# Attention, MLP and expert layer on one core: a softmax placed ahead of a Silu, key sums placed elsewhere, ranks by two products, and list pads issued from two queues

## The chip, the cores and the metric

The kernel runs on one core of one Trainium2 chip. The metric is the time of one execution on the device, in microseconds (us), as the median of several runs. The reader needs five engines of the core: TensorE (PE in the rows; its weight loads are PEld), VectorE (DVE), ScalarE (ACT), GpSimd (POOL) and SyncE (SP), each with its own queue of instructions that it takes strictly in order. An engine waits for another by a semaphore.

## The reference

```
# attention over pooled keys: 8 batches, 8 heads, 576 queries, head size 64, pool 8
k_p, v_p = means of 8 rows of k, v                       # 72 keys a head
attn = softmax(scale * q @ k_p^T) ; out = attn @ v_p
# x: 4608 tokens x 512
x = (silu(x @ w_in)) @ w_out                             # 512 -> 2048 -> 512
# expert layer, 8 experts of 512 -> 1024 -> 512
skip = x @ w_skip ; logits = x @ w_gate                  # only tokens with skip > 0
e = argmax(logits) ; gate = softmax(logits)[e]
out = x + gate * (relu(x @ w1[e]) @ w2[e])               # else out = x
```

Each product of the MLP and of the experts is done in three passes, over a high part (rounded to fp32r) and a low part (the rest) of both operands: high by high, high by low, low by high.

## The kernel before

**Stages.** Everything is one program. Pass A goes over 12 blocks of 384 tokens (`b`) and the first 6 of 16 chunks of the hidden dimension (`f`); between its products stands the attention of the batches that come next. Pass B goes over the same 12 blocks with the other 10 chunks, and beside it the tokens of the block before get their dots with `w_skip` and `w_gate` (27 a block on VectorE), their expert (`choose`), and their place in that expert's list in HBM (`rank` on TensorE, `find_place` on VectorE, `scatter` on GpSimd). Then all engines meet at the end of a block of code, and the experts' loop starts in a second one, from the lists.

**What sets the order.** The order on each engine is written out by hand. In the first block of pass A (`b == 0`) each engine has a function `opening(p)`, with `p` from 0 to 23, four values a chunk. TensorE's sequence in chunk `f` is: `up(f)` channels 0 and 1 (six products into bank `p_h`), `opening(4f)`, `up(f)` channels 2 and 3, `opening(4f+1)`, two thirds of `down(f-2)` (products into `p_y`), `opening(4f+2)`, the last third, `opening(4f+3)`. ScalarE does `opening(4f)`, `opening(4f+1)`, `silu(f)` (high part and full value of the hidden chunk), `opening(4f+2)`, two `high_weight`, `opening(4f+3)`. VectorE has `low_g(f)` where ScalarE has `silu(f)`. Ahead of the first block each engine has a straight list of calls for batch 0.

**The attention pieces.** `fold_keys(n, half)` on VectorE (L1147, L1149, L1152) adds the 8 rows of each pool, for half the heads of batch `n`; `fold_values` is the same on GpSimd (L1461 to L1466), and `fold_second_keys` (L1472 to L1477) does one half of batch 1's keys there. TensorE's `transpose_keys` (L567) and ScalarE's `block_keys` (L906, L907) make `k_blk` from them. A query tile (five a batch) goes through `transpose_q` (L575), `copy_qT` (L913), `scores` (L589), `shift` (maximum and subtraction on VectorE, L1171 and L1174), `exp` (L919), `invert` (sums and reciprocals, L1181 to L1186), `normalise` (GpSimd, L1483), `transpose_probs` (L598), `copy_pT` (L928) and, with others, `values` (L614). `high_x` (L942) and `low_x` (L1192) split the result. `scores` of batch 0 and 1 cannot use their bank before the `shift` of two calls earlier, and `up(0)` cannot start before `shift(0, 3, 1)`, which reads `p_h`.

**The ranks.** `rank(b)` multiplies the mask of 384 tokens by 8 experts (three tiles of 128) with the strictly triangular matrix `before` for the rank inside a tile, and adds, with the matrix `ones`, the counts of the tiles ahead; the fourth group of 8 columns is the total, by a mask tile of zeros.

**The end of the first code block.** SP issues `pad(e)`: 128 empty rows behind the list of expert `e`, whose end it reads from `ends`. Four pads stand ahead of the load of the first tile (`e_rows`, L556), four behind it.

Of the kernel before, what the change touches and what calls it, by code (L numbers as in the profile page):

```python
# [8 lines left out]
ALU = mybir.AluOpType  # L9
# [3 lines left out]
P = 128  # L13
# [131 lines left out]
def network(nc, q, k, v, w_in, w_out, w_skip, w_gate, w1, w2, out):  # L145
# [73 lines left out]
    mask = route_mem.put("mask", [P, BJ + 1, NE])  # L219
# [38 lines left out]
    with ExitStack() as ctx:  # L258
# [21 lines left out]
        with ExitStack() as banks:  # L280
# [34 lines left out]
            ends_ready, pad_turn, padded, bounds_chain = sem("ends_ready"), sem("pad_turn"), sem("padded"), sem("bounds_chain")  # L315
# [23 lines left out]
            FIRST_ORDER = tuple(FIRST_AT.values()) + (7,)  # L339

# [3 lines left out]
            def _(sp):  # L344
# [200 lines left out]

                def pad(e):
                    end = sp.value_load(ends[0:1, e:e + 1], min_val=e * REGION, max_val=e * REGION + TOKENS)
                    return sp.dma_start(lists[bass.ds(end, P), :], pad_row[:])
# [8 lines left out]
                for e in range(4, NE):  # L557
                    pad(e).then_inc(padded, 16)

            @block.tensor  # L560
            def _(pe):
# [56 lines left out]
                def opening(p):  # L618
# [280 lines left out]
            def _(act):  # L899
# [182 lines left out]
                exp(0, 3)  # L1082
                for b in range(NB):
                    for f in range(FA):
                        tau, p0 = third_at(b, f)
                        if b == 0:
# [4 lines left out]
                            if f < 4:  # L1091
                                high_weight(2 * f + 4)
# [747 lines left out]
```

## Time and profile before

| | |
|---|---|
| runs | 1416.92, 1415.17, 1416.29 us: median 1416.29 |
| the profiled execution | 1416.13 us, of which the span is 1414.3 |
| TensorE | 1342.0 us busy, 95% of the span, mean granted clock 0.979 |
| VectorE, ScalarE, GpSimd | 51%, 36%, 17% busy |
| span by stage | batch 0's attention to 39.9, first block of pass A to 103, pass A to about 495, pass B to 1020, routes and pads to 1040, experts to 1414 |

A span is read from its bound: TensorE is busy in nearly all of it, so what counts is each stretch in which it is idle or runs at the lower of its two clocks, and each product that it need not do. The granted clock is 1.00 at 2.4 GHz and 0.50 at 1.2 GHz.

### The profile page before, as it was taken

What the parts mean: (1) busy time and instruction counts of PE and PEld (TensorE: products, weight loads), DVE (VectorE), ACT (ScalarE), POOL (GpSimd) and SP (SyncE); (2) the same over time, 40 slices, a digit from 0 to 9 for tenths busy, and PEclk for the clock granted to TensorE, in tenths of its full rate; (3) what the DMA queues carried; (4) which work ended last, traced back from release to release, by engine and by line L of the source; (5) the groups of instructions that cost most, each with busy time, mean ns of one, the idle gap of its engine ahead of it and who ended that gap; (6) DMA issues with size and microseconds to landing.
All of it is one profiled execution on the core that took longest, in us unless ns stands there. A gap on an engine that the chain in (4) does not pass through costs nothing. (4 is left out here: it accounts for less than half of the span.)

```text
span 1414.3 us, 20482 instructions
## 1 busy us (share of the span) xinstructions
PE 1342.0 (95%) x7136; PEld 1160.1 (82%) x7136; DVE 727.3 (51%) x1717; ACT 503.3 (36%) x960; POOL 238.9 (17%) x214
## 2 busy tenths in 40 slices
PE   4779999999999999999999999999958999999997
PEld 3668888888888899999999999999846888888776
DVE  7556465454541136555765556755758222222843
ACT  3545455454553331122211111212437222222733
POOL 5544453322410100000000000000010000000000
PEclk9789999999999999999999999999969999999999
DMA  8536646534411382321022321221468211111721
GB/s 222 140 96 176 159 124 172 144 116 128 128 68 68 124 307 69 113 101 57 34 90 101 112 91 38 88 93 68 145 211 318 79 38 45 44 38 45 266 93 40
DMA packets 136033, 162.23 MB, mean 115 GB/s; under 512 B 45042, under 2 KB 90098, under 8 KB 135952
## 3 DMA queue, kind: packets, MB, share of 16 engines
q1 hardware_dynamic: 130832, 148.99, 33.4%
q0 software_dynamic: 5120, 12.19, 2.3%
q8 instruction: 48, 0.79, 0.2%
q14 instruction: 33, 0.27, 0.1%
HBM read 109.05 MB, written 56.98 MB: 117 GB/s over the span
## 5 line engine op out<-in xcount | busy, mean ns | idle before, releaser
L1197 DVE TENSOR_TENSOR g_lo<-g_full,g_hi 128x384 fp32r<-128x384 f32 x192 | 118.2, 616 | 297.2 <-ACT g_hi L1042 297.2
L747 PE MATMUL p_h<-x_hi,win_hi 128*128 128x384 f32 x768 | 266.2, 347 | 0.8 <-issue 0.8
L747 PE MATMUL p_h<-x_hi,win_lo 128*128 128x384 f32 x768 | 260.0, 339 | 0.0
L747 PE MATMUL p_h<-x_lo,win_hi 128*128 128x384 f32 x768 | 259.1, 337 | 0.0
L1040 ACT ACTIVATE g_full<-p_h 128x384 f32<-128x384 f32 x192 | 94.0, 490 | 423.1 <-PE p_h L747 422.9
L777 PE MATMUL p_y<-wout_hi,g_hi 128*128 128x512 f32 x576 | 231.9, 403 | 0.0
L777 PE MATMUL p_y<-wout_hi,g_lo 128*128 128x512 f32 x576 | 228.0, 396 | 0.0
L777 PE MATMUL p_y<-wout_lo,g_hi 128*128 128x512 f32 x576 | 226.9, 394 | 0.0
L1289 DVE CUSTOM_DVE_ANT_0 product<-rows,w_score 128x512 f32<-128x512 f32 x297 | 186.6, 685 | 0.0
L1693 PE MATMUL pe_y<-e,hT 128*128 128x512 f32 x672 | 170.1, 402 | 4.7 <-DVE hT L1774 4.7
L1682 PE MATMUL pe_h<-e,exT 128*128 128x512 f32 x672 | 169.8, 402 | 1.5 <-DVE exT L1759 1.5
L747 PEld LDWEIGHTS p_h<-x_hi,win_hi 128*128 128x128 f32 x768 | 145.6, 190 | 10.1 <-issue 4.2
L747 PEld LDWEIGHTS p_h<-x_lo,win_hi 128*128 128x128 f32 x768 | 145.5, 190 | 5.8
L1682 PEld LDWEIGHTS pe_h<-e,exT 128*128 128x128 f32 x672 | 126.1, 191 | 29.5 <-issue 1.9
L1693 PEld LDWEIGHTS pe_y<-e,hT 128*128 128x128 f32 x672 | 122.4, 189 | 30.5 <-DVE result L1766 5.9
L747 PEld LDWEIGHTS p_h<-x_hi,win_lo 128*128 128x128 f32 x768 | 145.1, 189 | 0.0
L777 PEld LDWEIGHTS p_y<-wout_hi,g_lo 128*128 128x128 f32 x576 | 108.2, 188 | 24.1
L777 PEld LDWEIGHTS p_y<-wout_hi,g_hi 128*128 128x128 f32 x576 | 108.5, 188 | 19.8 <-issue 3.1
L777 PEld LDWEIGHTS p_y<-wout_lo,g_hi 128*128 128x128 f32 x576 | 108.5, 188 | 17.6
L1525 POOL DMA_INDIRECT lists<-rows,place_i x36 | 35.9, 998 | 496.1 <-DVE place_i L1330 448.6
L1774 DVE TENSOR_TENSOR hT<-pe_hT,hT 128x512 fp32r<-128x512 f32 x56 | 38.6, 690 | 115.5 <-ACT hT L1726 115.5
L1042 ACT ACTIVATE g_hi<-p_h 128x384 fp32r<-128x384 f32 x192 | 93.8, 488 | 0.0
(165 smaller groups left out, 1455.2 us busy)
## 6 DMA issues: line engine op xcount, KB each, us to landing
e_raw<-in_moe_w SPq DMA_DIRECT2D x64, 512.0 KB, 5.0
xT_hi<-x_hi SPq DMA_DIRECT2D x24, 384.0 KB, 3.4
xT_lo<-x_lo SPq DMA_DIRECT2D x24, 384.0 KB, 4.5
y_half<-y_sb SPq DMA_DIRECT2D x12, 768.0 KB, 4.9
x_hi<-xT_hi SPq DMA_DIRECT2D x12, 768.0 KB, 6.0
x_lo<-xT_lo SPq DMA_DIRECT2D x12, 768.0 KB, 7.5
rows<-y_half SPq DMA_DIRECT2D x12, 768.0 KB, 4.5
out<-rows SPq DMA_DIRECT2D x12, 768.0 KB, 3.5
```

What stands on the lines that cost most here:

```text
L747: last = nc.tensor.matmul(p_h[s % 2][:, 0:BT], win[pw][:, slot, ch * P:(ch + 1) * P], x[px][:, ch, cols], start=ch == 0 and i == 0, stop=c ...
L777: last = nc.tensor.matmul(p_y[:, j, :], g[s % G_RING][pg][:, j * P:(j + 1) * P], wout[pw][:, slot_of(f), :], start=f == first_f and i == 0 ...
L1040: nc.scalar.activation(g_full[s % 2][:], p_h[s % 2][:, 0:BT], ACT.Silu)
L1042: nc.scalar.activation(g[s % G_RING][0][:], p_h[s % 2][:, 0:BT], ACT.Silu).then_inc(g_hi_done, 1)
L1197: nc.vector.tensor_tensor(g[s % G_RING][1][:], g_full[s % 2][:], g[s % G_RING][0][:].bitcast(F32), ALU.subtract).then_inc(g_lo_done, 1)
L1289: nc.vector.tensor_tensor_reduce(out=product[:, i % 2, :], in0=rows[b % 2][:, j, 0:DM], in1=w_score[:, n, :], scale=1.0, scalar=0.0, op0=A ...
L1525: nc.gpsimd.indirect_dma_start(out=lists[:, :], out_offset=bass.IndirectOffsetOnAxis(place_i[:, j:j + 1], 0), in_=rows[b % 2][:, j, :], in ...
L1682: last = nc.tensor.matmul(p_h[:, half, :], exT[px][:, ch, :], w1_p(e, pw, ch, half), start=n == 0, stop=n == 3 * DC - 1)
L1693: last = nc.tensor.matmul(p_y[:], hT[ph][:, f, :], w2_p(e, pw, f), start=half == 0 and n == 0, stop=half == 1 and n == 11)
L1774: nc.vector.tensor_tensor(hT[1][:, half * 4:half * 4 + 4, :], p_hT[:, half], hT[0][:, half * 4:half * 4 + 4, :].bitcast(F32), ALU.subtract ...
```

## The change

Seven edits of the order or of the instructions:

1. On VectorE `fold_keys(1, 1)` stands behind the four `low_x` of the first two thirds and one `shift`, not ahead of them; `fold_keys(2, 0)` is moved from `opening(11)` to `opening(5)`, ahead of `low_g(1)`, and `fold_keys(2, 1)` from `opening(16)` to `opening(13)`, ahead of `low_g(3)`.
2. The softmax of tile 4 of batch 0 (`exp(0, 4)`) and `block_keys(1)` stand ahead of `silu(0)` on ScalarE; before, `exp(0, 4)` stood with two others between `silu(2)` and `silu(3)`. `invert(0, 4)`, `normalise(0, 4)`, `transpose_probs(0, 4)` and `copy_pT(0, 4)` follow it forward.
3. The splits of the weights (`high_weight`, `low_weight`) go one chunk earlier: pieces 4 and 5 ahead of the first block.
4. On GpSimd `fold_values(1, 0)` goes from chunk 2 to chunk 0, `fold_values(1, 1)` from 3 to 1.
5. `rank` is two products over all 24 columns, one with `before` and one with `ones`, side by side in `p_t`.
6. `find_place` adds the tile counts on VectorE: two instructions more for the routes and two more for the base.
7. SP issues pads 0 to 2, ScalarE pads 3 to 7, behind its last `take_high` and a wait for `ends_ready`.

```diff
@@ one function for both queues
+            def pad(eng, e):
+                end = eng.value_load(ends[0:1, e:e + 1], ...)
+                return eng.dma_start(lists[bass.ds(end, P), :], pad_row[:])
@@ sync
-                pad(0).then_inc(first_padded, 16)
-                for e in range(1, 4):
-                    pad(e).then_inc(padded, 16)
+                pad(sp, 0).then_inc(first_padded, 16)
+                for e in range(1, 3):
+                    pad(sp, e).then_inc(padded, 16)
                 sp.wait_ge(first_padded, 16)
                 sp.wait_ge(y_stored, 16 * NB)
                 sp.wait_ge(scattered, 16 * BJ * NB)
                 sp.dma_start(e_rows[:], lists[0:P, :]).then_inc(e_rows_in, 16)
-                for e in range(4, NE):
-                    pad(e).then_inc(padded, 16)
@@ tensor: opening
                     if p in (8, 9):
                         scores(1, 1, p - 8)
+                        transpose_probs(0, 4, p - 8)
...
                         scores(1, 3, p - 12)
-                        transpose_probs(0, 4, p - 12)
@@ tensor: rank
-                    nc.tensor.matmul(p_t[:, 0:(BJ + 1) * NE], before[:], mask[:].rearrange("p j e -> p (j e)"), start=True, stop=False)
-                    for j in range(BJ):
-                        for i in range(j + 1, BJ + 1):
-                            last = nc.tensor.matmul(p_t[:, i * NE:(i + 1) * NE], ones[:], mask[:, j, :], start=False,
-                                                    stop=j == BJ - 1)
+                    for i, lhsT in enumerate((before, ones)):
+                        last = nc.tensor.matmul(p_t[:, i * BJ * NE:(i + 1) * BJ * NE], lhsT[:],
+                                                mask[:].rearrange("p j e -> p (j e)"), start=True, stop=True)
@@ scalar: opening
-                    if p == 2:
+                    if p == 1:
                         block_keys(1)
+                        exp(0, 4)
...
-                        exp(0, 4)
                         exp(1, 0)
                         exp(1, 1)
-                    if p in (12, 13):
-                        copy_pT(0, 4, p - 12)
+                    if p in (8, 9):
+                        copy_pT(0, 4, p - 8)
@@ scalar: behind the pieces of expert 1
+                act.wait_ge(ends_ready, 1)
+                act.sem_inc(act_pad_turn, 1)
+                for e in range(3, NE):
+                    pad(act, e).then_inc(padded, 16)
@@ vector: opening
-                    if p == 0:
-                        invert(0, 3)
-                    if p in (4, 5):
-                        shift(1, 0, p - 4)
+                    if p in (0, 1):
+                        invert(0, 3 + p)
+                    if p in (1, 5):
+                        shift(1, 0, p // 5)
+                    if p == 5:
+                        fold_keys(2, 0)
...
-                    if p == 11:
-                        invert(0, 4)
-                        fold_keys(2, 0)
...
+                    if p == 13:
+                        fold_keys(2, 1)
...
-                    if p == 16:
-                        fold_keys(2, 1)
@@ vector: ahead of the first block
-                fold_keys(1, 1)
                 low_x(0, 0)
                 low_x(0, 1)
                 shift(0, 3, 0)
                 low_x(1, 0)
                 low_x(1, 1)
+                fold_keys(1, 1)
                 shift(0, 3, 1)
@@ vector: find_place
                     step(nc.vector.tensor_tensor(route[:], rank, base..., ALU.add))
+                    for j in range(1, BJ):
+                        step(nc.vector.tensor_tensor(route[:, j:BJ, :], route[:, j:BJ, :], tile_sum[:, j - 1, :]..., ALU.add))
...
-                    step(nc.vector.tensor_tensor(base[:], p_t[:, BJ * NE:(BJ + 1) * NE], base[:], ALU.add))
+                    for j in range(BJ):
+                        step(nc.vector.tensor_tensor(base[:], tile_sum[:, j, :], base[:], ALU.add))
@@ gpsimd: opening
                         normalise(0, 3)
-                        low_weight(4)
-                        low_weight(5)
+                        normalise(0, 4)
+                        fold_values(1, 0)
+                    if f in (0, 1, 2):
+                        low_weight(2 * f + 6)
+                        low_weight(2 * f + 7)
                     if f == 1:
-                        low_weight(6)
-                        low_weight(7)
+                        fold_values(1, 1)
```

ScalarE around `silu(0)` (`g_full_76` and `g_hi`), before; `qT_82<-p_x` is `copy_qT(1, 0)`, `probs_92` the softmax of tile 4, `probsT` is `copy_pT`:

```order
L913 ACTIVATE qT_82<-p_x 128x512
L1040 ACT_TABLE_LOAD
L1040 ACTIVATE g_full_76<-p_h 128x384
L1042 ACTIVATE g_hi<-p_h 128x384
L906 ACTIVATE k_blk<-p_x 64x4x72
L907 ACTIVATE k_blk<-p_x 64x4x72
L959 ACTIVATE win_hi<-y_sb 128x512
L959 ACTIVATE wout_hi<-w_raw_104 128x512
L913 ACTIVATE qT_81<-p_x 128x512
L1040 ACTIVATE g_full_77<-p_h 128x384
L1042 ACTIVATE g_hi<-p_h 128x384
```

and now:

```order
L955 ACTIVATE win_hi<-y_sb 128x512
L955 ACTIVATE wout_hi<-w_raw_104 128x512
L909 ACTIVATE qT_82<-p_x 128x512
L902 ACTIVATE k_blk<-p_x 64x4x72
L903 ACTIVATE k_blk<-p_x 64x4x72
L915 ACTIVATE probs_92<-probs_92 128x576
L1036 ACT_TABLE_LOAD
L1036 ACTIVATE g_full_76<-p_h 128x384
L1038 ACTIVATE g_hi<-p_h 128x384
L955 ACTIVATE win_hi<-w_raw_105 128x512
L955 ACTIVATE wout_hi<-y_sb 128x512
L909 ACTIVATE qT_81<-p_x 128x512
```

The blocked keys and the exponential now stand ahead of the table load that Silu needs, and there is still one such load here. Weight pieces 4 and 5 stand ahead of all of it, and pieces 6 and 7 where 4 and 5 stood.

VectorE from `low_g(0)` (`g_full_76`) to `low_g(1)` (`g_full_77`), before; `probs_93` is written by `shift(1, 0)`:

```order
L1197 TENSOR_TENSOR g_lo<-g_full_76,g_hi 128x384
L1171 TENSOR_REDUCE top<-p_s 128x4
L1174 TENSOR_TENSOR probs_93<-p_s,top 128x288
L1171 TENSOR_REDUCE top<-p_s 128x4
L1174 TENSOR_TENSOR probs_93<-p_s,top 128x288
L1197 TENSOR_TENSOR g_lo<-g_full_77,g_hi 128x384
```

and now, where the rows on `raw` and `k_sum` are `fold_keys(2, 0)`:

```order
L1183 TENSOR_REDUCE total<-probs_92 128x8
L1185 TENSOR_SCALAR total<-total 128x8
L1188 RECIPROCAL inv_98<-total 128x8
L1173 TENSOR_REDUCE top<-p_s 128x4
L1176 TENSOR_TENSOR probs_93<-p_s,top 128x288
L1199 TENSOR_TENSOR g_lo<-g_full_76,g_hi 128x384
L1173 TENSOR_REDUCE top<-p_s 128x4
L1176 TENSOR_TENSOR probs_93<-p_s,top 128x288
L1149 TENSOR_TENSOR raw<-raw 72x4x256
L1151 TENSOR_TENSOR raw<-raw 72x4x128
L1154 TENSOR_TENSOR k_sum<-raw 72x256
L1199 TENSOR_TENSOR g_lo<-g_full_77,g_hi 128x384
```

`invert(0, 4)` (the three rows that end in `inv_98`) stands ahead of `shift(1, 0, 0)`, and a fold of batch 2's keys between `shift(1, 0, 1)` and `low_g(1)`.

TensorE at a rank of pass B, between the last `up` product and the first `down` product of a chunk, before:

```order
L747 MATMUL p_h<-x_hi,win_lo 128x384
L788 MATMUL p_t<-mask,before 128x32
L791 MATMUL p_t<-mask,ones 128x8 x6
L777 MATMUL p_y<-wout_hi,g_hi 128x512
```

and now (each row stands for two instructions of the trace, the two halves of an fp32 product):

```order
L745 MATMUL p_h<-x_hi,win_lo 128x384
L787 MATMUL p_t<-mask,before 128x24
L787 MATMUL p_t<-mask,ones 128x24
L775 MATMUL p_y<-wout_hi,g_hi 128x512
```

Six narrow products with `ones` became one, and both products have 24 columns.

## Rows read from the trace of the kernel before

**Rows 1.** Waits of TensorE: waited for, us in total, times, longest.

```profile
PE pe_xT L1663 <- PEq L280: 14.7, 1, 14.7
...
PE p_t L598 <- POOL probs L1483: 8.3, 3, 5.8
```

**Rows 2.** Stretches: busy us of PE, PEld, DVE, ACT, POOL, then clock, DMA share, GB/s.

```profile
67.00:72.00 5.00, 5.00 (x23) 4.81 (x22) 0.95 (x5) 1.01 (x3) 1.15 (x1) 0.56 0.94 255
...
85.00:100.00 15.00, 13.87 (x79) 10.91 (x78) 5.74 (x11) 10.37 (x18) 3.71 (x3) 0.89 0.25 63
...
560.00:1010.00 450.00, 450.00 (x2327) 409.56 (x2326) 274.44 (x869) 95.64 (x212) 31.50 (x32) 1.00 0.22 79
```

**Rows 3.** TensorE's timeline, opening: start, us, instruction, count, idle before and releaser.

```profile
34.98 1.55 PE L614 MATMUL p_x<-probsT,v_sum 72*64 72x192 f32 x8 [5.27 <-DVE x_lo L1192]
...
39.89 0.66 PE L747 MATMUL p_h<-x_hi,win_hi 128*128 128x384 f32 x1 [0.82 <-issue]
...
46.57 0.66 PE L575 MATMUL p_x<-ident,q_rows 128*128 128x128 f32 x4 [0.60 <-ACT k_blk L907]
...
50.79 0.60 PE L598 MATMUL p_t<-ident,probs 128*72 128x128 f32 x4 [0.77 <-ACT probsT L928]
...
54.52 0.73 PE L589 MATMUL p_s<-k_blk,qT 128*128 128x144 f32 x4
...
66.62 1.07 PE L598 MATMUL p_t<-ident,probs 128*72 128x128 f32 x4 [5.79 <-POOL probs L1483]
...
76.17 0.73 PE L589 MATMUL p_s<-k_blk,qT 128*128 128x144 f32 x4 [0.67 <-DVE probs L1174]
...
84.34 0.44 PE L567 MATMUL p_x<-ident,k_sum 72*128 72x72 f32 x4 [3.47 <-DVE k_sum L1152]
```

**Rows 4.** VectorE's timeline, opening.

```profile
9.38 1.22 DVE L1147 TENSOR_TENSOR raw_first<-raw_first 72x1024 f32<-72x1024 f32 x1 [0.76 <-DMA raw_first<-in_k]
...
27.94 2.28 DVE L1147 TENSOR_TENSOR raw_first<-raw_first 72x1024 f32<-72x1024 f32 x1
...
33.00 1.37 DVE L1152 TENSOR_TENSOR k_sum<-raw_first 72x256 f32<-72x256 f32 x1
```

**Rows 5.** GpSimd's timeline, opening.

```profile
32.50 1.59 POOL L1474 TENSOR_TENSOR raw_first<-raw_first 72x512 f32<-72x512 f32 x1
```

**Rows 6.** ScalarE's timeline, opening.

```profile
43.65 1.28 ACT L1040 ACT_TABLE_LOAD   x1
```

**Rows 7.** TensorE's timeline at one rank of pass B.

```profile
570.08 1.49 PE L791 MATMUL p_t<-mask,ones 128*128 128x8 f32 x12
...
571.42 0.47 PE L777 MATMUL p_y<-wout_hi,g_hi 128*128 128x512 f32 x1
```

**Rows 8.** VectorE's timeline behind the same rank.

```profile
571.82 0.18 DVE L1328 TENSOR_TENSOR route<-route,mask 128x24 f32<-128x24 f32 x1
...
576.87 0.56 DVE L1197 TENSOR_TENSOR g_lo<-g_full,g_hi 128x384 fp32r<-128x384 f32 x1 [4.38 <-ACT g_hi L1042]
```

**Rows 9.** TensorE's timeline at the last rank.

```profile
1022.99 2.71 PE L791 MATMUL p_t<-mask,ones 128*128 128x8 f32 x12
```

**Rows 10.** SP's timeline at the end of the first code block.

```profile
1027.95 4.18 SPq L548 DMA_DIRECT2D lists<-pad_row  x4
...
1034.36 0.34 SPq L556 DMA_DIRECT2D e_rows<-lists  x1
...
1035.46 3.98 SPq L548 DMA_DIRECT2D lists<-pad_row  x4
```

**Rows 11.** VectorE's timeline, same place.

```profile
1031.86 3.49 DVE L278 TENSOR_TENSOR e<-e_raw,e 128x1024 fp32r<-128x1024 f32 x3
```

**Rows 12.** ScalarE's timeline, same place.

```profile
1025.34 1.06 ACT L275 ACTIVATE e<-e_raw 128x1024 fp32r<-128x1024 f32 x1 [3.04 <-DMA e_raw<-in_moe_w]
```

**Rows 13.** DMA issues: count, KB each, us from issue to landing.

```profile
e_rows<-lists SPq DMA_DIRECT2D x30, 264.0 KB, 2.7
...
lists<-pad_row SPq DMA_DIRECT2D x8, 264.0 KB, 2.2
```

More of the change, by code:

```diff
@@ L218, in network @@
     route = route_mem.put("route", [P, BJ, NE])
-    mask = route_mem.put("mask", [P, BJ + 1, NE])
+    mask = route_mem.put("mask", [P, BJ, NE])
     best = route_mem.put("best", [P, BJ])
@@ L314, in network @@
             score_copied, first_padded = sem("score_copied"), sem("first_padded")
-            ends_ready, pad_turn, padded, bounds_chain = sem("ends_ready"), sem("pad_turn"), sem("padded"), sem("bounds_chain")
+            ends_ready, pad_turn, act_pad_turn, padded, bounds_chain = sem("ends_ready"), sem("pad_turn"), sem("act_pad_turn"), sem("padded"), sem("bounds_chain")
             LAST = step_b(NB - 1, FB - 1)
@@ L339, in network @@
             FIRST_ORDER = tuple(FIRST_AT.values()) + (7,)
+            def pad(eng, e):
+                end = eng.value_load(ends[0:1, e:e + 1], min_val=e * REGION, max_val=e * REGION + TOKENS)
+                return eng.dma_start(lists[bass.ds(end, P), :], pad_row[:])
             block = banks.enter_context(nc.Block())
@@ L1082, in _ @@
                 exp(0, 3)
+                high_weight(4)
+                high_weight(5)
                 for b in range(NB):
@@ L1090, in _ @@
                             opening(4 * f + 2)
-                            if f < 4:
-                                high_weight(2 * f + 4)
-                                high_weight(2 * f + 5)
+                            if f < 3:
+                                high_weight(2 * f + 6)
+                                high_weight(2 * f + 7)
                             opening(4 * f + 3)
@@ L1326, in find_place @@
                     rank = p_t[:, 0:BJ * NE].rearrange("p (j e) -> p j e", e=NE)
+                    tile_sum = p_t[:, BJ * NE:2 * BJ * NE].rearrange("p (j e) -> p j e", e=NE)
                     step(nc.vector.tensor_tensor(route[:], rank, base[:].unsqueeze(1).to_broadcast([P, BJ, NE]), ALU.add))
-                    step(nc.vector.tensor_tensor(route[:], route[:], mask[:, 0:BJ, :], ALU.mult))
+                    for j in range(1, BJ):
+                        step(nc.vector.tensor_tensor(route[:, j:BJ, :], route[:, j:BJ, :],
+                                                     tile_sum[:, j - 1, :].unsqueeze(1).to_broadcast([P, BJ - j, NE]), ALU.add))
+                    step(nc.vector.tensor_tensor(route[:], route[:], mask[:], ALU.mult))
                     step(nc.vector.tensor_reduce(place[:], route[:], AX.X, ALU.add))
                     nc.vector.tensor_tensor(place_i[:], place[:], active[:], ALU.add).then_inc(place_ready, 1)
-                    step(nc.vector.tensor_tensor(base[:], p_t[:, BJ * NE:(BJ + 1) * NE], base[:], ALU.add))
+                    for j in range(BJ):
+                        step(nc.vector.tensor_tensor(base[:], tile_sum[:, j, :], base[:], ALU.add))
                     if b == NB - 1:
@@ L1533, in opening @@
                         normalise(0, 3)
-                        low_weight(4)
-                        low_weight(5)
-                    if f == 1:
-                        low_weight(6)
-                        low_weight(7)
-                    if f == 2:
-                        fold_values(1, 0)
-                        low_weight(8)
-                        low_weight(9)
-                        normalise(0, 4)
+                        normalise(0, 4)
[3 more added lines that the diff above has]
+                        low_weight(2 * f + 7)
+                    if f == 1:
+                        fold_values(1, 1)
                     if f == 3:
@@ L1546, in opening @@
                         normalise(1, 1)
-                        low_weight(10)
-                        low_weight(11)
-                        fold_values(1, 1)
                     if f == 4:
@@ L1563, in _ @@
                 fold_second_keys()
-                low_weight(2)
-                low_weight(3)
+                for i in range(2, 6):
+                    low_weight(i)
                 for b in range(NB):
```

6 lines of the change are left out of this document (1 added, 5 removed).

## The prediction, as it was made

> **What bounds the kernel.** I read the waits of TensorE first. They are few: 14.7 us ahead of the first transpose of the experts and 8.3 us in three waits for normalised probabilities are the longest [rows 1]. In pass B there is none: TensorE is busy 450.00 of 450 us at full clock, while VectorE has 274 us of work and ScalarE 96 [rows 2]. So in pass B each product taken out of TensorE's queue shortens the span, and the other engines' work costs nothing while it fits their idle time. Next I read TensorE's timeline in the opening, where most waits are: 5.27 us up to 34.98, 0.60 at 46.57, 0.77 at 50.79, 5.79 at 66.62, 3.47 at 84.34 [rows 3]. Each long idle stretch is paid twice. Four transposes took 0.60 us at 50.79 and 1.07 us at 66.62, right behind the wait [rows 3]; the granted clock was 0.56 from 67 to 72 and 0.89 from 85 to 100, that is 4.4 us and 3.3 us at half speed, worth 2.2 and 1.7 us [rows 2]. Last I read the end of the first code block: TensorE idles 14.7 us, and SP's last pad is issued at 1039.44, when VectorE has long ended (1035.35) [rows 10, 11].
>
> **Ranks in pass B.** The 12 instructions with `ones` took from 570.08 to 571.42, 1.34 us or 0.112 us each, whatever their 8 columns [rows 7]. Two of them stay, with 24 columns, so 10 go: 1.12 us a rank. Eleven ranks lie in pass B, where TensorE is the bound: 12.3 us. Could 24 columns cost more? If the two kept took twice as long, the saving would be 0.9 us a rank, 9.9 us in all. VectorE gets four more short steps a block; one step is about 0.22 us from start to start (the row at 571.82 is one, busy 0.18) [rows 8], so 0.9 us. They end ahead of `low_g` of the next chunk, which follows an idle time of 4.38 us [rows 8], so I cost them at nothing. Without that cover they would cost 0.9 us a block, 9.7 us.
>
> **The end of the first code block.** At the last rank nothing covers the products: 12 of them took 2.71 us, 0.226 us each at the low clock [rows 9]. Ten fewer bring the routes 2.26 us forward. Two added steps give 0.43 us of it back before the places are known (1.8 us earlier), and two more before the ends are (1.4 us earlier). Now follow each queue. VectorE: its last low parts end at 1031.86 + 3.49 = 1035.35 [rows 11], so 1033.9. SP: three pads, then the load of the first tile, which waited for the scatters until 1034.36 [rows 10] and so goes at 1032.5; it ends at 1032.9. ScalarE: its last copy ends at 1026.40 [rows 12], the ends are ready before that, the first pad follows some 0.8 us later (as 1035.46 follows 1034.70 on SP), and five pads at 1.22 us apart (four took 3.98 us with their gaps [rows 10]) end at 1032.4. So VectorE ends last, at about 1033.9, and not SP at 1035.46 + 3.98 = 1039.44. The first tile lands 1032.5 + 2.7 = 1035.2 (2.7 us is what this load takes, 2.2 us a pad [rows 13]), just behind the code block's end of 1034.4. TensorE, whose wait ended at 1040.36, starts at 1035.2: 5.2 us. Bounds: if ScalarE needs twice SP's time for a pad, its queue ends at 1038.4 and the gain is 1 us; if the load lands early, 5.7 us.
>
> The Trainium skill (DMA: Bandwidth & Descriptors, Issuing engines are not separate DMA queues) says that issuing from several engines only saves the sequencer's time of issuing, and that this is usually small beside the transfer. Here the row is against its last half: eight issues took 4.18 + 3.98 us, one transfer 2.2 us [rows 10, 13]. By the page the edit would bring next to nothing, by the row 5 us; I go by the row.
>
> **The opening, first wait.** VectorE started `fold_keys(1, 1)` at 27.94 and ended it at 34.37 [rows 4]; `low_x(0, 0)`, for which TensorE waited, stood behind it. With the fold moved, `low_x(0, 0)` follows its high part at 28.8 and TensorE goes on at 29.7 without a wait. But the fold now stands ahead of `shift(0, 3, 1)`, on which `up(0)` hangs. It starts when the fourth `low_x` is done, at about 32.5, and its length depends on GpSimd. Alone its first add took 1.22 us (at 9.38), beside GpSimd 2.28 us, the third 1.37 us [rows 4]. The two engines take turns: GpSimd's add started at 32.50, while VectorE's second ran until 32.97, and took 1.59 us; VectorE's third then ended only behind it [rows 4, 5]. So alone the fold needs 2.4 us, fully beside GpSimd 6.4 us; by turns, against GpSimd's own fold and one weight split, it ends at 36.4. One shift (0.9 us) later, at 37.4, `up(0)` starts, and not at 39.89 [rows 3]: 2.5 us (0.9 to 4.1).
>
> The Trainium skill (SBUF — State Buffer, Terms) calls the port pair of VectorE and GpSimd an exclusive lock that is held for the whole instruction. The trace agrees: of the two adds at 32.5 each waited for the other's end [rows 4, 5]. It speaks against this change, which puts two folds of VectorE beside those of GpSimd.
>
> **`silu(0)`.** `block_keys(1)` no longer stands behind the table load (1.28 us [rows 6]) and two Silus, so the wait of 0.60 us at 46.57 goes: 3.2 us ahead there. But ScalarE now does one exponential (0.7 us) more before the load, and the copy for which TensorE waited at 50.79 comes after load, two Silus, two weight pieces and two copies: at 49.3. So 1.5 us ahead at that point [rows 3].
>
> **The fold ahead of `low_g(1)`.** `fold_keys(2, 0)` starts at about 47.7, beside `fold_values(1, 0)` on GpSimd, and by turns ends at 52.3. `low_g(1)` and `shift(1, 1, 0)` come behind it, so the `scores` of 54.52 [rows 3] come at about 54.9: 0.4 us late, all gains lost so far.
>
> **Tile 4 and the big wait.** The wait of 5.79 us at 66.62 was for tile 4's probabilities, behind a Silu, a table load and the fold. Now they are ready at about 46.3, and their transposes are at 52 and 55. The wait goes, and so does its slow stretch of 2.2 us: at the `scores` ahead of `down(1)` TensorE is 8 us ahead. Then `fold_keys(2, 1)` stands ahead of `low_g(3)` and `shift(1, 4, 0)`: VectorE reaches it at 65.6, ends it at 68.9 and the shift at 70.3. TensorE needs that shift at 66.7, so a new wait of 3.6 us stands there, and the row at 76.17 comes at 70.3 [rows 3]: 5.9 us ahead, with slow products behind it that take 2 of these again. In exchange the key sums of the 84.34 row are long there: its wait of 3.47 us goes, 7.3 us ahead at that row, and its slow stretch too (1.7 us). Together the opening gives 9.0 us. Bounds: 3 us if each fold contends as at 27.94, 13 us if both meet GpSimd idle and no new wait arises.
>
> **Other edits.** The weight splits and GpSimd's order are hidden: none of the longest waits is put down to a split [rows 1, 3]. Pads 3 to 7 on ScalarE hold nothing up, as it is idle until the experts. The loads of batch 2's second keys go some 10 us earlier and meet less traffic.
>
> **Sum.** 12.3 + 5.2 + 9.0 = 26.5 us. The profiled execution took 1416.13 us, 0.16 below the median of 1416.29; so 1416.13 - 26.5 = 1389.6 us.
>
> **Rivals.**
> - *The opening gives back most.* The folds contend each time. For: 6.4 us at 27.94. Against: half of GpSimd's work is earlier too. 3 + 17.5 us: 1395.6.
> - *The new waits don't arise.* GpSimd is done when the folds start. For: it is busy in 17% of the span only. Against: its value fold was put just there. 13 + 17.5: 1385.6.
> - *The pads are bound by transfers or by ScalarE's slower issue.* For: pads, scatters and the first tile are in flight together. (The Trainium skill's rule above, taken at its word, is this case.) Against: 2.2 us a pad, overlapping. The end gives 1.4 us: 1393.4.
> - *The ranks save nothing*, as wider products take what narrow ones did. Against: in pass B 2327 products of mostly 384 and 512 columns took 450 us, 0.19 us each with their weights [rows 2]. 14.2 us: 1401.9.
> - *Slower.* VectorE's strict queue holds `low_g(3)` behind `fold_keys(2, 1)`, whose load SP issues only behind weight piece 11, which itself waits for GpSimd. If the load came more than 26.5 us after VectorE asks for it, the kernel would be slower; with 30 us, 1419.6. Against: asked for at 65.6, issued near 54.4.
> - *No change at all*, the waits only moving: the ranks speak against it.
>
> **Chances.** Forecast 0.50; opening gives back 0.20; no new waits 0.12; pads bound 0.08; ranks save nothing 0.05; slower 0.03; no change 0.02. The first four cases lie from 1385.6 to 1395.6; with the bounds of the terms the range is 1384 to 1398. A measurement can tell 0.2% (2.8 us) from no change. Faster by more than that: 0.95; within: 0.02; slower: 0.03.
>
> **What would show it.** Ranks: four instructions, 0.4 us, in each block of pass B, and TensorE still without a wait. End: the experts' first transpose 14.7 - 5 us behind the last rank's products or less, VectorE's low parts last. Opening: no wait for tile 4's probabilities; a wait of 5 us or so ahead of `up(0)`; one of 2 us ahead of `scores(1, 1, 1)`; one of 3 to 4 us ahead of `scores(1, 4, 1)`; none ahead of the transposed keys. I am wrong if VectorE's folds take above 6 us, or a DMA is named as the releaser.

## The result: 17 us faster, where 26.5 were forecast

| | predicted | measured |
|---|---|---|
| time, us | 1389.6 (1384 to 1398) | 1399.18 median of 4 (1396.59 to 1400.29) |
| before | 1416.29 | 1416.36 median of 4 (1415.17 to 1416.92) |
| ratio | 0.981 | 0.9877, 95% interval 0.9865 to 0.989 |

The change makes the kernel 1.2% faster, and the time lies 1.2 us above the range's upper end. The profiled execution took 1398.68 us, with a span of 1396.9. One warning for what follows: executions of one and the same kernel lie some us apart (before: 1414.4 to 1415.7 us where the mean granted clock was 0.982, 1416.1 to 1417.4 where it was 0.979; the four of the changed kernel 3.7 us), so differences of 1 us are read from stretches of a trace and not from medians.

Where did 9.6 us of the forecast go? The waits of TensorE in the changed kernel first (waited for, us in total, times, longest), which answer to [rows 1]:

```profile
PE pe_xT L1662 <- DMA e_rows<-lists: 13.5, 1, 13.5
PE p_s L587 <- DVE probs L1176: 10.5, 4, 4.4
```

The waits for GpSimd's probabilities fell from 8.3 us to 2.6. In their place stand waits for VectorE's `shift` (the tile `probs` written by VectorE): these 10.5 us, and 7.0 us ahead of the first products of the network (the row at 39.25 below). At the end of the first code block TensorE idles 13.5 us where it idled 14.7.

TensorE's timeline in the opening answers to [rows 3]. This trace counts from a first instruction that lies 0.37 us earlier against the rest: the values' product that stood at 28.16 before is at 28.53.

```profile
28.53 0.87 PE L612 MATMUL p_y<-probsT,v_sum 72*64 72x192 f32 x8 [0.19 <-DVE v_sum L1164]
...
39.25 0.66 PE L745 MATMUL p_h<-x_hi,win_hi 128*128 128x384 f32 x1 [7.00 <-DVE probs L1176]
...
51.19 1.04 PE L596 MATMUL p_t<-ident,probs 128*72 128x128 f32 x4 [1.72 <-ACT probsT L924]
...
61.21 1.27 PE L587 MATMUL p_s<-k_blk,qT 128*128 128x144 f32 x4 [4.43 <-DVE probs L1176]
...
78.59 1.30 PE L587 MATMUL p_s<-k_blk,qT 128*128 128x144 f32 x4 [3.45 <-DVE probs L1176]
...
86.14 0.42 PE L565 MATMUL p_x<-ident,k_sum 72*128 72x72 f32 x4
...
102.69 0.73 PE L587 MATMUL p_s<-k_blk,qT 128*128 128x144 f32 x4 [1.95 <-DVE probs L1176]
...
105.34 0.60 PE L596 MATMUL p_t<-ident,probs 128*72 128x128 f32 x4
```

Three of these places in the kernel before, the first and the last two:

```profile
28.16 0.87 PE L614 MATMUL p_y<-probsT,v_sum 72*64 72x192 f32 x8 [0.20 <-DVE v_sum L1162]
...
102.47 1.30 PE L589 MATMUL p_s<-k_blk,qT 128*128 128x144 f32 x4 [1.95 <-DVE probs L1174]
...
106.59 0.60 PE L598 MATMUL p_t<-ident,probs 128*72 128x128 f32 x4
```

Counted from the products at 28.5 and 28.2, the `scores` behind the wait of 1.95 us come at 74.16 us now and at 74.31 before. So up to there the opening gained 0.15 us. The transposes behind twelve products of the network come at 76.81 and not at 78.43, 1.6 us ahead: the row of the `scores` is 0.73 us here and was 1.30 (full clock, not half), and so are the products behind it. That is all the opening gave, and most of it is a slow stretch that didn't come. Such a stretch comes and goes: behind the same wait of 1.95 us this row took 1.30 us in run 5 below and 0.73 us in run 6.

The ranks answer to [rows 7]: two products of two passes each, at the first and the last block.

```profile
568.83 0.30 PE L787 MATMUL p_t<-mask,before 128*128 128x24 f32 x2
568.97 0.38 PE L787 MATMUL p_t<-mask,ones 128*128 128x24 f32 x2
...
1008.62 0.62 PE L787 MATMUL p_t<-mask,before 128*128 128x24 f32 x2 [1.86 <-DVE mask L1316]
```

From the first rank to the last one it is 439.79 us. The same two places before, and the experts' first transposes:

```profile
569.94 0.30 PE L788 MATMUL p_t<-mask,before 128*128 128x32 f32 x2
...
1022.54 0.63 PE L788 MATMUL p_t<-mask,before 128*128 128x32 f32 x2 [1.86 <-DVE mask L1316]
...
1040.36 1.08 PE L1663 MATMUL pe_xT<-ident,e_rows 128*128 128x128 f32 x4 [14.67 <-PEq L280]
```

That was 1022.54 - 569.94 = 452.60 us. Pass B gave 12.8 us.

The end of the first code block, TensorE, SP, ScalarE and GpSimd, answers to [rows 9, 10, 12]:

```profile
1023.22 1.08 PE L1662 MATMUL pe_xT<-ident,e_rows 128*128 128x128 f32 x4 [13.55 <-DMA e_rows<-lists]
...
1019.36 0.34 SPq L556 DMA_DIRECT2D e_rows<-lists  x1
1022.73 0.40 SPq L271 DMA_DIRECT2D e_raw<-in_moe_w  x1
...
1013.00 6.43 ACTq L344 DMA_DIRECT2D lists<-pad_row  x5
...
1014.35 0.97 POOL L1530 DMA_INDIRECT lists<-rows,place_i  x1 [0.30 <-issue]
```

ScalarE's five pads end at 1019.43, the low parts of VectorE at 1019.99, SP's tile load at 1019.70. Yet SP's next instruction stands at 1022.73. What holds the block is in the rows of the line at which a block ends, one for each engine (duration in ns, first and last start in us); first the changed kernel, then the kernel before:

```profile
L280 DVEq DRAIN  x1: 3530/3530/3530, 1016.5 to 1016.5; - x1
...
L280 POOLq DRAIN  x1: 3013/3013/3013, 1019.5 to 1019.5; - x1
```

```profile
L280 POOLq DRAIN  x1: 3013/3013/3013, 1034.5 to 1034.5; - x1
```

GpSimd begins its drain when its last scatters are in (1019.3) and needs 3.0 us for it. It did so before too, from 1034.5 to 1037.5, but then SP's pads lasted to 1039.44 and hid it. From the last rank's first product to the experts' first transposes it is 1023.22 - 1008.62 = 14.6 us, and it was 1040.36 - 1022.54 = 17.8: 3.2 us, not 5.2. Behind that point the traces are nearly equally long (373.7 and 373.9 us). Counted from the values' products, the first rank comes 1.5 us earlier than before (540.30 for 541.78 us). The three traces with the old opening (the kernel before, runs 1 and 2 below) have 541.8 to 542.2 us for that stretch, the four with the changed one (the changed kernel, runs 3, 7 and 8) 539.5 to 540.6: the opening gives 1.2 to 2.7 us. The sum is 1.5 + 12.8 + 3.2 + 0.3 for what lies behind, less the 0.37 us by which this span begins earlier: 17.4, the difference of the spans (1414.3 - 1396.9).

### The profile page after: what moved, and what is told of

The parts are those of the page before. It is cut to its first block, busy times and chain, and to the rows that moved or that the text cites. A ratio compares the mean times of both kernels' runs of the same rounds, so it can differ in the third digit from the quotient of the medians.

```text
span 1396.9 us, 20292 instructions
## 1 busy us (share of the span) xinstructions
PE 1325.7 (95%) x7016; PEld 1144.6 (82%) x7016; DVE 738.3 (53%) x1764; ACT 503.1 (36%) x960; POOL 239.7 (17%) x214
## 4 chain that ended last, share of the span: by engine, by line
PE 84%; DVE 8%; ACT 3%; issue 2%; DMA 1%; DVEq 0%; POOL 0%; ACTq 0%; SPq 0%; POOLq 0%
PE p_h L745 28%; PE p_y L775 27%; PE pe_y L1692 9%; PE pe_h L1681 9%; DVE e L278 3%; PE p_s L587 3%; PE p_x L612 2%; PE p_t L596 2%; PE pe_hT L1673 2%; PE p_x L573 1%; PE pe_xT L1662 1%; DVE total L1183 1%; DMA raw_first<-in_k 1%; DVE raw L1151 1%; ACT probs L915 0%
## 5 line engine op out<-in xcount | busy, mean ns | idle before, releaser
L745 PEld LDWEIGHTS p_h<-x_hi,win_hi 128*128 128x128 f32 x768 | 145.7, 190 | 16.4 <-issue 10.5
```

Of the source, the lines that this page charges most:

```text
L745: last = nc.tensor.matmul(p_h[s % 2][:, 0:BT], win[pw][:, slot, ch * P:(ch + 1) * P], x[px][:, ch, cols], start=ch == 0 and i == 0, stop=c ...
```

## The experiments

Each was timed beside the kernel before, whose median there was 1415.13 us (runs 1 to 4), 1415.17 (runs 5 to 8) and 1416.66 (runs 9 to 11).

**1. The ranks alone.** The diff is the part of the change in `rank`, `choose` and `find_place`, on the kernel before.

> The kernel before with the two-product ranks alone. Theory A (the ranks gave what the prediction said, and the shortfall lies elsewhere): 11 blocks of pass B save 1.12 to 1.15 us each, 12.3 to 12.7 us, and the last rank brings the ends 1.3 us and the places 1.7 us forward, which the old queue of pads on SP passes on: 1416.3 - 14.1 = 1402.2 us. Rival B (the wider products or the four added steps of VectorE cost something in pass B that the changed kernel hides): 9.9 us + 1.3 = 11.2, 1405.1 us. In the profile A wants the first rank at the old place (569.9) and the eleventh 11.5 us ahead of its old place.

Measured 1400.74 us (1398.80 to 1401.25) against 1415.13, ratio 0.9894 (0.9879 to 0.9909): 14.4 us between the medians, 15.6 between the spans of the profiled runs. The rows:

```profile
570.38 0.30 PE L789 MATMUL p_t<-mask,before 128*128 128x24 f32 x2
...
1010.20 0.40 PE L789 MATMUL p_t<-mask,before 128*128 128x24 f32 x2 [1.86 <-DVE mask L1313]
...
1025.43 1.09 PE L1665 MATMUL pe_xT<-ident,e_rows 128*128 128x128 f32 x4 [14.61 <-PEq L280]
```

From the first rank to the last it is 439.82 us, as in the changed kernel, so theory A holds for pass B: 12.8 us come from there. The end of the block is 15.2 us long, 2.6 us less than before, with all pads still on SP; theory A had 1.3 to 1.7 us for it. So the ranks give 15.4 of the change's 17.4 us, and the other two parts together 2.

**2. The pads alone.** The diff is `pad` for two engines, three pads on SP, five on ScalarE.

> The kernel before with pads 3 to 7 on ScalarE's queue alone. The prediction's theory (the issue of the pads is the bound): places and ends come at their old times, ScalarE's fifth pad is issued 6.4 us after its first, VectorE's low parts end at 1035.4, so the block opens at about 1035.8 and TensorE starts 4 us earlier: 1412.3 us. Theory C (transfers: eight pads in flight make the scatters and the first tile land later, and GpSimd's drain of 3.0 us begins only when the scatters are in): the last scatter lands 4.9 us after its issue and not 4.0, the tile 3.4 us after its own and not 2.7, so TensorE starts at 1039.1 and not at 1040.4: 1.3 us, 1415.0 us.

Measured 1416.14 us (1412.28 to 1416.62), ratio 0.9999 (0.999 to 1.0008): nothing. The end of the block took 1040.45 - 1023.34 = 17.1 us, 0.7 less than before. GpSimd's drain and SP's tile load tell why:

```profile
L280 POOLq DRAIN  x1: 3013/3013/3013, 1036.7 to 1036.7; - x1
```

```profile
1036.56 0.34 SPq L556 DMA_DIRECT2D e_rows<-lists  x1
...
1040.45 1.08 PE L1665 MATMUL pe_xT<-ident,e_rows 128*128 128x128 f32 x4 [13.96 <-PEq L280]
```

All pads are issued by 1035.2 (the start of ScalarE's drain), 11.9 us behind the last rank; it was 16.9 us. But the tile's load, which waits for the scatters, goes at 1036.56, and went at 1034.36 in a trace whose last rank began 0.8 us earlier: 1.4 us later. The drain starts then and not before. The forecast's mechanism, issue, was removed, and transfers and drain took its place. Theory C had the place right and still took too much for the size, 1.3 for 0.7 us: the last scatter took 5.4 us to land, where it had 4.9, and the tile 2.8, where it had 3.4, so here the drain was the later of the two.

**3. The opening alone.** The diff is all of the change to `opening`, the heads of the queues and the weight splits, on the kernel before.

> The kernel before with the moved folds, softmax of tile 4 and weight splits alone. The prediction: 9.0 us, 1407.3 us. Theory D (VectorE's fold of batch 2's keys waits behind weight splits of GpSimd that stand ready in its queue, and so gives back what the other moves gain): 1.2 us, 1415.1 us, with the third add of that fold taking 5 to 6 us again and the waits of 7.0, 4.4 and 3.5 us of TensorE in the same places as in the changed kernel.

Measured 1416.25 us (1413.76 to 1417.20), ratio 1.0 (0.9991 to 1.0009). The opening brings nothing that can be told from no change, where I had forecast 9.0 us. VectorE's third add of the fold took 5.75 us here too.

**4. GpSimd's second value fold ahead of the splits.**

```
@@ GpSimd opening(f), f == 0
                         fold_values(1, 0)
+                        fold_values(1, 1)
                     if f in (0, 1, 2):
                         low_weight(2 * f + 6)
                         low_weight(2 * f + 7)
-                    if f == 1:
-                        fold_values(1, 1)
```

> The changed kernel, with GpSimd's second value fold moved ahead of the weight splits 6 to 9, so that behind the first value fold stands a chain of adds that wait for one another, and not four splits that are ready. Theory D (a ready split behind a split keeps the port, adds that wait for each other let VectorE in): the third add of VectorE's fold ends at about 54.8 instead of 59.7, the scores for which TensorE waited 4.4 us at 61.21 come at 56.6, and with the slow stretch behind it gone the time is 4 to 5 us below the changed kernel, 1394.5 us. Rival E (VectorE gets the port only when GpSimd's whole queue has run dry, whatever is in it): the third add ends above 59 as before and the time is 1399 us or above. Rival F (the wait moves to the fold of the other half of the keys, at 73.9): the wait at 61.21 goes, another grows by as much, 1399 us.

Measured 1396.28 us (1394.09 to 1399.05), ratio 0.9872 (0.9857 to 0.9888). The times alone do not part it from the changed kernel (1396.59 to 1400.29 us); the rows do, so both sides are shown. The changed kernel, VectorE (lines 1149 to 1154) and GpSimd:

```profile
49.94 2.32 DVE L1149 TENSOR_TENSOR raw<-raw 72x1024 f32<-72x1024 f32 x1
...
53.98 5.76 DVE L1154 TENSOR_TENSOR k_sum<-raw 72x256 f32<-72x256 f32 x1
...
53.48 1.06 POOL L1471 TENSOR_TENSOR v_sum<-raw_first 72x256 f32<-72x256 f32 x1
54.50 1.27 POOL L1497 TENSOR_TENSOR win_lo<-w_raw,win_hi 128x512 fp32r<-128x512 f32 x1
55.73 1.28 POOL L1497 TENSOR_TENSOR wout_lo<-y_sb,wout_hi 128x512 fp32r<-128x512 f32 x1
56.98 1.26 POOL L1497 TENSOR_TENSOR win_lo<-y_sb,win_hi 128x512 fp32r<-128x512 f32 x1
58.20 1.26 POOL L1497 TENSOR_TENSOR wout_lo<-y_sb,wout_hi 128x512 fp32r<-128x512 f32 x1
```

And with the value folds together:

```profile
52.93 0.84 DVE L1154 TENSOR_TENSOR k_sum<-raw 72x256 f32<-72x256 f32 x1
...
63.73 2.63 DVE L1185 TENSOR_SCALAR total<-total 128x8 f32<-128x8 f32 x1
...
53.44 3.00 POOL L1466 TENSOR_TENSOR raw_first<-raw_first 72x1024 f32<-72x1024 f32 x1
...
63.82 1.29 POOL L1497 TENSOR_TENSOR win_lo<-w_raw,win_hi 128x512 fp32r<-128x512 f32 x1
65.07 1.26 POOL L1497 TENSOR_TENSOR wout_lo<-w_raw,wout_hi 128x512 fp32r<-128x512 f32 x1
...
55.24 0.73 PE L587 MATMUL p_s<-k_blk,qT 128*128 128x144 f32 x4 [1.04 <-DVE probs L1176]
```

Read first the changed kernel. Up to the second add the engines go by turns, as forecast: VectorE's first add ends at 52.26, 1.1 us behind the end of GpSimd's (51.18), and its second one 0.55 us behind GpSimd's second. Then VectorE's third add stands ready at 53.98. GpSimd's own third add ends at 54.54, and a split begins at 54.50, and three more, and only when the last of them ends, at 59.46, VectorE's add runs. It took 5.76 us; an add of that size takes 0.42 us where nothing stands in its way (run 9, the row at 37.40). In the second kernel a fold follows there and not a split, and VectorE's third add takes 0.84 us: the whole fold takes 4.90 us, close to the 4.6 forecast, and not 9.80. `low_g(1)` comes at 53.69, the wait of 4.4 us ahead of `scores(1, 1, 1)` is 1.0 us. And the effect appears again where the splits now are: at 63.73 an instruction of 8 elements a partition waits 2.6 us, through the rest of one split and two more. Theory D holds, E falls: it isn't a long queue that counts but what stands in it. Part of the gain was lost at two later places, as rival F had it (TensorE waits 2.15 us at 67.57 and 3.10 us at 73.09, for 3.45 at one place), but not all: from the values' products to the first rank it is 537.1 us, 3.2 less than in the changed kernel.

**5. and 6. The shifts ahead of the first fold**, alone and with the order of run 4.

```
@@ VectorE, ahead of the loops
-                fold_keys(1, 1)
                 shift(0, 3, 1)
                 shift(0, 4, 0)
                 shift(0, 4, 1)
+                fold_keys(1, 1)
```

> The changed kernel, with VectorE's fold of batch 1's second keys moved again, behind the three shifts of tiles 3 and 4. Theory D (the fold waits behind splits that stand ready on GpSimd; what stands behind it waits too): the wait of 7.0 us ahead of the first products of the network goes to 1.5 us, TensorE is 5.5 us ahead there; the fold meets four ready splits and ends at about 40.9, so TensorE waits 2.5 us ahead of the transposes of those keys, and 3 us stay: 1396 us. Rival G (the keys' fold isn't hidden anywhere in this stretch): all 5.5 us are given back at the transposes of the keys, 1399 us. Rival H: the fold finds the port free and 5.5 us or more stay, 1393 us.

> The changed kernel with both orders: the shifts ahead of the keys' fold on VectorE, and GpSimd's two value folds in a row ahead of the splits 6 to 9. Theory D: the gains of the two add, some 3 us each, since they remove different waits (7.0 us at 39.25 and 4.4 us at 61.21): 1393 us. Rival G (one of them only moves the wait of the other): no better than the better of the two alone, 1396 us.

Alone 1398.98 us (1397.75 to 1400.32), no gain: the wait of 7.0 us fell to 1.37, and everything was given back, partly at the keys' transposes, partly here, at VectorE's next fold and TensorE's wait for what stands behind it:

```profile
51.43 6.01 DVE L1151 TENSOR_TENSOR raw<-raw 72x512 f32<-72x512 f32 x1
...
41.83 0.58 PE L565 MATMUL p_x<-ident,k_sum 72*128 72x72 f32 x4 [4.89 <-issue]
...
61.40 0.82 PE L587 MATMUL p_s<-k_blk,qT 128*128 128x144 f32 x2 [8.26 <-DVE probs L1176]
```

Rival G had the time right and its place only in part. With both orders 1394.05 us (1393.31 to 1395.43), 5.1 us below the changed kernel and nearer to theory D's 1393 than to rival G's 1396; the stretch to the first rank is 534.8 us, where it is 542.1 in run 5. An earlier start is only worth something where the next fold isn't held by splits.

**7. and 8. GpSimd's drain, and two pads behind the tile.**

```
@@ GpSimd scatter(past, b)
-                    pool.wait_ge(scattered, 16 * BJ * (b + 1))
+                    if b < NB - 1:
+                        pool.wait_ge(scattered, 16 * BJ * (b + 1))
@@ SP (run 8 alone)
-                for e in range(1, 3):
-                    pad(sp, e).then_inc(padded, 16)
                 sp.wait_ge(first_padded, 16)
...
                 sp.dma_start(e_rows[:], lists[0:P, :]).then_inc(e_rows_in, 16)
+                for e in range(1, 3):
+                    pad(sp, e).then_inc(padded, 16)
```

> The changed kernel without GpSimd's wait for its last scatters (SP waits for the same scatters ahead of the first tile's load, and GpSimd's drain at the block's end follows). Theory C: GpSimd's drain of 3.0 us starts at about 1015.4 and not at 1019.5, so the next block opens at 1020.4 with VectorE's and SP's ends and not at 1022.7. TensorE still waits for the first tile, which lands at 1022.8: 0 to 0.4 us gained, 1399 us, and the wait ahead of the experts' first transposes unchanged within 0.5 us. Rival I (the drain is the bound, not the tile): TensorE starts 2.3 us earlier, 1397 us. Rival J (the drain waits for the scatters by itself): nothing moves, and the drain's row is longer by as much as it starts earlier.

> The changed kernel without GpSimd's last wait, and with SP's pads 1 and 2 issued behind the load of the first tile. Theory C (the scatters and the tile are slow because pads share their way): two pads of 264 KB less are ahead of them, at some 380 GB/s 1.4 us, so the tile lands 1.3 us earlier, at 1021.5, SP's two late pads end at 1020.5, and TensorE starts 1.3 us earlier than in the changed kernel: 1397.9 us. Rival I (issue is the bound, as the prediction had it): no change or up to 0.5 us later, as SP ends later.

Run 7: 1398.86 us (1397.43 to 1400.01). Run 8: 1397.13 us (1396.41 to 1399.81). GpSimd's drain and TensorE's first transposes in 7, then the last rank and the transposes in 8:

```profile
L280 POOLq DRAIN  x1: 8275/8275/8275, 1011.8 to 1011.8; - x1
```

```profile
1022.13 1.12 PE L1663 MATMUL pe_xT<-ident,e_rows 128*128 128x128 f32 x4 [13.14 <-DMA e_rows<-lists]
```

```profile
1008.94 0.62 PE L787 MATMUL p_t<-mask,before 128*128 128x24 f32 x2 [1.86 <-DVE mask L1316]
...
1022.05 1.09 PE L1663 MATMUL pe_xT<-ident,e_rows 128*128 128x128 f32 x4 [12.07 <-DMA e_rows<-lists]
```

In run 7 the drain starts at 1011.8 and lasts until 1020.1. The tile's load, which waits for the scatters, was issued at 1018.66. So the drain waits for the scatters by itself (rival J), but it ends 1.5 us behind their landing and not 3.2. The block opens at 1020.34 in run 7, and TensorE still starts 14.2 us behind the last rank, 0.4 less than in the changed kernel: it waits for the tile. With two pads fewer ahead of the tile it is 13.1 us, 1.1 less again, and so 1.5 less than in the changed kernel, where theory C wanted 1.3. So two things bounded the end at almost the same time, the drain and the transfers, and issue was neither. The late pads without the drain's edit were not run.

**9. to 11. What follows from it.** Run 9 is run 6 with one more readiness moved (high parts of pieces 3 to 5 behind the queries' copy, so that GpSimd has one ready split and not four when the fold starts), and the last fold behind the shift that TensorE waits for. Run 10 is 9 with the edits of 8, run 11 is 6 with these.

```
@@ ScalarE, ahead of the loops
-                high_weight(3)
                 exp(0, 3)
-                high_weight(4)
-                high_weight(5)
@@ ScalarE opening(p), p == 0
                         copy_qT(1, 0)
+                        for i in (3, 4, 5):
+                            high_weight(i)
@@ VectorE opening(p)
-                    if p == 13:
-                        fold_keys(2, 1)
                     if p in (14, 15):
                         shift(1, 4, p - 14)
                         low_x(2, p - 14)
+                    if p == 14:
+                        fold_keys(2, 1)
```

> The kernel of the run with both orders, with two more edits: ScalarE makes the high parts of weight pieces 3 to 5 only behind the copy of the next queries, so that only one split is ready when VectorE's first moved fold starts; and the fold of batch 2's second keys stands behind the shift and the low part of x that TensorE waits for. Theory D: the first add of the first fold takes 1.2 to 1.7 us instead of 4.86, the fold ends at 38 instead of 41.3, and the wait of 4.9 us ahead of the keys' transposes falls to 1 us or less; the wait of 3.1 us at 74.8 goes too. Of these 7 us some come back as new waits at the same fold beside the value folds: 1394.1 - 5 = 1389 us. Rival G (whatever is freed here is given back at the next fold): 1394 us.

> The kernel of the run before this one with the two late pads and without GpSimd's last wait. Theories C and D: the end of the first code block gives its 1.5 us again, whatever the opening does, since it stands 900 us behind it: 1389 - 1.5 = 1387.5 us. Rival: the two don't add, as the first weights of the experts then come in later: 1389 us.

> The kernel with both orders (1394.1 us) with the two late pads and without GpSimd's last wait: 1.5 us less again, 1392.5 us. If theory C is wrong and the 1.7 us between medians of the late pads and the changed kernel were scatter, 1394 us.

Run 9: 1387.78 us (1385.96 to 1391.98), 28.9 us below the kernel before and 6.3 below run 6. The first fold and the keys' transposes in it:

```profile
35.44 1.21 DVE L1148 TENSOR_TENSOR raw_first<-raw_first 72x1024 f32<-72x1024 f32 x1
...
37.40 0.42 DVE L1153 TENSOR_TENSOR k_sum<-raw_first 72x256 f32<-72x256 f32 x1
...
38.10 0.42 PE L565 MATMUL p_x<-ident,k_sum 72*128 72x72 f32 x4
```

The first add takes 1.21 us (4.86 in run 6 beside ready splits), the fold ends at 37.8 after 2.4 us, and the wait of 4.9 us is gone. At this fold readiness alone was moved against run 6, so theory D holds, and rival G's 1394 us is out. From the values' products to the first rank it is 530.7 us, 11.1 less than in the kernel before: with the splits out of the folds' way the opening gives more than the 9.0 us forecast.

One place in the kernel before narrows theory D. VectorE's second add of a fold, and two splits of GpSimd:

```profile
62.53 1.63 DVE L1149 TENSOR_TENSOR raw<-raw 72x512 f32<-72x512 f32 x1
...
61.92 1.69 POOL L1492 TENSOR_TENSOR win_lo<-y_sb,win_hi 128x512 fp32r<-128x512 f32 x1 [3.29 <-ACT win_hi L959]
63.58 1.70 POOL L1492 TENSOR_TENSOR wout_lo<-y_sb,wout_hi 128x512 fp32r<-128x512 f32 x1
```

Here VectorE, ready at 62.53, got its turn between the two: its add ended at 64.16, and the second split took 1.70 us and not 1.27. The high part of that second piece was done at 62.36, when the first split had begun. Run 9 has such a case too (0.71 us for an instruction of 8 elements at 38.52). Wherever a split passed VectorE in these traces, its high part was done before the instruction ahead of it on GpSimd began. So "ready" may have to mean ready that early; no run varied this alone.

Run 10: 1387.42 us (1386.88 to 1388.15), ratio 0.9796 (0.9782 to 0.9809), the best kernel of the study. Between the medians of 9 and 10 lie 0.4 us, with run 9's times spread over 6 us; between the spans of their profiled runs 1.8. By the rows, from the last rank's first product to the experts' first transposes, it is 14.16 us in run 9 and 13.17 in run 10. Run 11: 1392.86 us (1392.37 to 1393.81), 1.2 below run 6, and the same stretch is 13.69 for 14.57 us. So the end's edits are worth 0.9 to 1.0 us in these two pairs, and 1.5 in run 8.

## Why the prediction missed, step by step

- **Ranks in pass B.** Right: 12.3 forecast, 12.8 measured, by the duration of the twelve rows, and the wider products cost nothing (two passes in 0.38 us).
- **The end.** The step that fails is "So VectorE ends last, at about 1033.9". Five pads took 6.4 us on ScalarE (1.5 us apart, where SP's 1.22 was taken), and that didn't matter. What I left out is GpSimd's own end, 3.0 us behind the scatters' landing, whose row was in the trace of before, hidden. And the step "lands 1032.5 + 2.7" took transfer times from a trace in which half the pads came later. With all eight pads issued ahead of the tile's load, the last scatter took 4.9 us to land and not 4.0, the tile 3.4 and not 2.7. 5.2 forecast, 3.2 measured, of which the ranks gave 2.6. The Trainium skill (DMA: Bandwidth & Descriptors, Issuing engines are not separate DMA queues) says that a second issuing engine saves only sequencer time, and that all transfers share the same engines. I put the row of 8.2 us of issue against it; run 2 measured 0.7 us, nearer to the Trainium skill's side.
- **First wait.** VectorE went on at once and `low_x(0, 0)` cost no wait, as forecast. The fold ended at 38.3 (37.9 in the old count) and not at 36.4, since two splits of GpSimd followed one another in its way. `up(0)` came at 39.25 (38.9 in the old count) and not at 37.4: 1.0 us ahead, not 2.5.
- **`silu(0)`.** The wait at 46.57 went as forecast. The copy at 50.79 was to be 1.5 us ahead, and it is 0.03 behind (51.19 less 0.37): the 1.5 us that the first fold had cost.
- **The fold ahead of `low_g(1)`.** This is the step that cost most: "beside `fold_values(1, 0)` on GpSimd, and by turns ends at 52.3". By turns was right for two adds of three. The third met four splits that the change itself had made ready, by moving the high parts ahead on ScalarE and the low parts ahead on GpSimd. It ended at 59.7 (59.4 in the old count), 7 us late: 1.9 by a later start, 5.2 by its length (9.8 us for 4.6). In the kernel before no more than two splits followed one another here, as each pair waited for its high parts; the first split of the second pair:

```profile
51.24 1.28 POOL L1492 TENSOR_TENSOR win_lo<-w_raw,win_hi 128x512 fp32r<-128x512 f32 x1 [1.47 <-ACT win_hi L959]
```

 The prediction had put those moves at nothing ("The weight splits and GpSimd's order are hidden") because TensorE never waits for a split. But VectorE does.
- **Tile 4 and the big wait.** The wait of 5.79 us went, and the new one ahead of `scores(1, 4, 1)` came, 3.45 us for a forecast 3.6. But with 6 us lost ahead of it nothing was left for it to eat. Of the 7.3 us ahead at the transposed keys 1.4 behind were left, and the products behind them at full clock made these up. Together the opening gave 1.5 us between these two traces, for a forecast 9.0.
- **Rivals.** The case that happened was the first, the opening gives back most, with 0.20, beside a piece of the third, pads bound by transfers. Its price of 3 us for the opening was a bound that assumed each fold to contend as at 27.94 (6.4 us); the changed kernel's `fold_keys(2, 0)` took 9.8 us (49.94 to 59.74), longer than my bound. Both signs that the prediction named for being wrong came: a fold above 6 us, and a DMA as the releaser, ahead of the experts' transposes.

The Trainium skill (SBUF — State Buffer, Terms) has the rule of the exclusive lock, held for a whole instruction, and the traces agree for each pair of instructions. The prediction had read it as a wait of one instruction's rest; the row at 53.98 waits for the rest of one and for four more.

## What to carry to other kernels

When work is made ready earlier on one of two engines that share a port, ask not only who waits for that work but who waits for that engine: in these traces a run of independent instructions, ready one behind another, held the port as a whole. When the longest thing at a barrier is removed, look up the end of every engine there, its drain included, in the trace of before, since the next bound has often been there all along. And transfer times from a trace hold only for as many transfers in flight as it had.

## What the runs showed of the hardware

- A VectorE instruction that stands ready was passed by up to four weight splits of GpSimd, one behind another: 5.76 us for an add that takes 0.42 us alone, 2.63 us for an instruction of 8 elements. Between GpSimd's chained adds, and between the last split and a fold's add, VectorE got its turn each time in these rows; between two splits it got it where the second's high part was done only after the first had begun (62.53 in the kernel before). Why a fold's first add yields where a split doesn't is open.
- GpSimd's drain took 3.01 us in each trace where it began behind the landing of its scatters, and ended 1.5 us behind that landing where it had begun earlier.
- A pad with its address read from a tile took 1.5 us from issue to issue on ScalarE's queue in the changed kernel (five in 6.43 us) and 1.2 us in run 8 (five in 5.32 us); on SP's queue 1.2 us in the kernel before and 1.45 us in the changed one (three in 3.25 us). What sets the pace is open: ScalarE issued beside SP in the changed kernel, nearly alone in run 8, and nearly alone in run 11 too, where it took 1.5 us again.
